# Passing from the first expert layer to the second: the last visit's results taken from PSUM by one-hot products

### Which function is being tuned?

```python
def _moe_ref(x, w_gate, w_noise, noise, w1, w2):        # N, D, E, F = 1536, 320, 8, 1024
    noisy_logits = x @ w_gate + np.log1p(np.exp(x @ w_noise)) * noise
    top2 = np.argpartition(-noisy_logits, 2, axis=1)[:, :2]
    ...
    for e in range(E):
        for k in range(2):
            mask = top2[:, k] == e
            h = np.maximum(x[mask] @ w1[e], 0.0)
            out[mask] += top2_w[mask, k, None] * (h @ w2[e])
    return out

def _moe2_ref(x, domain_probs, w1, w2):                 # E = 4
    p = domain_probs / (domain_probs.sum(-1, keepdims=True) + 1e-09)
    for e in range(E):
        h = np.maximum(x @ w1[e], 0.0)
        out += p[:, e:e + 1] * (h @ w2[e])
    return out
```

### What was edited?

What it does:

- Visit 7, the last fixed one, leaves its results in the four pY banks. ScalarE copies them as fp32r high halves and VectorE subtracts to give low halves (`y_hi`, `y_lo`).
- TensorE multiplies both halves by one-hot matrices `sel_t`, one for each tile of slots, into four banks (`last_bank`), one for each token tile of block 0: 32 products. They stand ahead of the branch on the count of visits.
- ScalarE copies each bank to `XB` with the tokens' weight for that expert. VectorE adds the other results, gathered by `near`, with weights that are zero where the result is the last visit's.
- GpSimd issues the eight gathers of block 0 once visits 0 to 6 are stored and all slots beyond them are zeroed; the zero fill covers the last fixed visit's slots too.
- The rows of block 0 are turned into six banks (`pS`) in place of two, two token tiles at a time.
- The one-hot matrices, places and weights are made by VectorE as extra work in visits 1 to 3. The loops over visits 2 to 7 on ScalarE and VectorE are written out.

```diff
@@ constants and tiles
+        sel_t = sb("sel_t", [P, ST, BLOCK], F32R)
+        near = sb("near", [P, 2, BT], U32)
+        near_G = ((G1, G2), (X[:, 4:6, :], X[:, 6:8, :]))
+        XB = X[:, 8:12, :]
+        y_hi = xrows[1][:, :, :].bitcast(F32R)
+        y_lo = [t[:, 0:XD] for t in (HH[0], HH[1], HL[0], HL[1])]
+        pS = ((pT[0], pT[1], pY[0]), (pY[1], pY[3], pY[2]))
+        last_bank = (pH[0], pH[1], pT[0], pT[1])
@@ sync
-            for v in range(MUST, V1):
+            for v in range(MUST - 1, V1):
                 sp.dma_start(ys[v * SLOT:(v + 1) * SLOT, :]...
@@ gpsimd
-            pool.wait_ge(rt_dest, 1)
-            pool.wait_ge(layer1_out, 1)
+            pool.wait_ge(near_placed, 1)
+            pool.wait_ge(ys_clear, 16 * (V1 - MUST + 1))
+            for q in range(2):
+                pool.wait_ge(ys_out[q], 16 * (MUST // 2 - q) + OUT_CREDIT)
             for hb in range(2 * BLOCKS):
                 if hb == 2:
+                    pool.wait_ge(rt_dest, 1)
+                    pool.wait_ge(layer1_out, 1)
                     pool.wait_ge(x2_ready, 4)
@@ scalar, visit1
+                if last:
+                    for n in range(ST):
+                        act.activation(y_hi[:, n, :], pY[n][:, 0:XD], ACT.Copy).then_inc(yh_done, 1)
                 act.wait_ge(ys_out[q], 16 * j + OUT_CREDIT)
                 for tt in range(2):
+                    if last:
+                        act.wait_ge(yl_done, tt + 1)
                     act.activation(acc[q][:, tt, :], pY[tt][:, 0:XD], ACT.Copy).then_inc(y_copied[0], 1)
@@ scalar, behind the visits
+            def weigh_last(tt):
+                act.wait_ge(last_mm, tt + 1)
+                act.activation(XB[:, tt, :], last_bank[tt][:, 0:XD], ACT.Copy, scale=w_last[:, tt:tt + 1]).then_inc(last_out, 1)
+
+            act.wait_ge(near_weighted, 1)
+            act.wait_ge(x_stored, 16)
+            act.wait_ge(ys_clear, 16 * (V1 - MUST + 1))
+            for tt in range(2):
+                weigh_last(tt)
             store_results(MUST - 1, 1)
-            act.wait_ge(ys_clear, 16 * (V1 - MUST))
+            for tt in range(2, BT):
+                weigh_last(tt)
@@ vector, routing work
+            def pick_slots(tiles):
+                dve.wait_ge(tails, 3)
+                for n in tiles:
+                    r = slice(0, min(P, KEPT - n * P))
+                    dve.tensor_scalar(sel_t[r, n, :], numbers[r, :], row_no[r, n:n + 1], filled[r, n:n + 1], ALU.is_equal, ALU.mult).then_inc(sel_made, 1)
...
+            chores = {0: {STEPS - 1: (spare_visits,)},
+                      1: {STEPS - 3: (slot_numbers,), STEPS - 1: (token_places,)},
+                      2: {STEPS - 3: (lambda: pick_slots((0, 1)),), STEPS - 1: (near_places,)},
+                      3: {STEPS - 3: (lambda: pick_slots((2, 3)),), STEPS - 1: (near_weights,)}}
+            for v in range(MUST):
+                visit1(v, v // 2, v % 2, last=v == MUST - 1, chores=chores.get(v, {}))
@@ vector, behind the branch
-            for hb in range(2):
-                mix_half(hb, 2 * hb, hb, reused=False)
-                prep(1, hb, 0, hb * HALF)
+            for tt in range(BT):
+                near_1, near_2 = (t[:, tt % 2, :] for t in near_G[tt // 2])
+                dve.wait_ge(last_out, tt + 1)
+                dve.wait_ge(gathered[tt // 2][tt % 2], 32)
+                dve.scalar_tensor_tensor(out=near_1, in0=near_1, scalar=w_rest[:, 0, tt:tt + 1], in1=XB[:, tt, :], op0=ALU.mult, op1=ALU.add).then_inc(mix, 1)
+                dve.wait_ge(mix, tt + 1)
+                dve.scalar_tensor_tensor(out=XB[:, tt, :], in0=near_2, scalar=w_rest[:, 1, tt:tt + 1], in1=near_1, op0=ALU.mult, op1=ALU.add).then_inc(x2_ready, 1)
...
@@ tensor
+            pe.wait_ge(sel_made, ST)
+            for tt in range(BT):
+                for n in range(ST):
+                    r = slice(0, min(P, KEPT - n * P))
+                    for m, y in enumerate((y_hi[:, n, :], y_lo[n])):
+                        if tt == 0:
+                            pe.wait_ge((yh_done, yl_done)[m], n + 1)
+                        ins = pe.matmul(last_bank[tt][:, 0:XD], sel_t[r, n, tt * P:(tt + 1) * P], y[r, :], start=(n + m == 0), stop=(n + m == ST))
+                ins.then_inc(last_mm, 1)
             pe.wait_ge(rt_tiles, 2)
@@ tensor, start of layer 2
-            pe.wait_ge(layer1_out, 1)
             pe.wait_ge(hl_done[1], H_CREDIT)
             pe.sem_inc(y_added, ADD_CREDIT)
 
-            pe.wait_ge(x2_ready, 2)
-            prep(1, 0, xrows[0])
+            pe.wait_ge(last_out, BT)
+            for n in range(2):
+                pe.wait_ge(y_copied[n], 2 * MUST + COPY_CREDIT)
+            for half in range(2):
+                pe.wait_ge(x2_ready, 2 * half + 2)
+                for k in range(3):
+                    for n in range(2):
+                        ins = turn(pS[half][k][:, n * P:(n + 1) * P], XB[:, 2 * half + n, :], k)
+                    ins.then_inc(tr_mm[1], 1)
             pe.wait_ge(wl_done[1], PIECES + 3)
             pe.wait_ge(xl_done[1], 3)
             up(1, 0, 0, 0, HALF, inc=False)
-            pe.wait_ge(x2_ready, 4)
-            prep(1, 1, xrows[1], (0, 1))
             up(1, 1, 0, 0, HALF, inc=False)
-            prep(1, 1, xrows[1], (2,))
```

More of the change, by code:

```diff
@@ L156, in build @@
         mix, x2_ready = sem("mix"), sem("x2_ready")
+        sel_made, near_placed, near_weighted, yh_done, yl_done, last_mm, last_out, spares_out = (
+            sem(n) for n in ("sel_made", "near_placed", "near_weighted", "yh_done", "yl_done", "last_mm", "last_out", "spares_out"))
         H_CREDIT, YMM_CREDIT, ADD_CREDIT, OUT_CREDIT, COPY_CREDIT = 2, 2, BT, 16, 2
@@ L253, in build @@
         cf = sb("cf", [1, 1])
+        numbers = sb("numbers", [P, BLOCK])
+        sel_t = sb("sel_t", [P, ST, BLOCK], F32R)
+        row_no, filled = (sb(n, [P, ST]) for n in ("row_no", "filled"))
+        free_to = sb("free_to", [P, 1])
+        of_last, of_rest, place, part_of = (sb(n, [P, 2, BT]) for n in ("of_last", "of_rest", "place", "part_of"))
+        w_rest, w_last2 = (sb(n, [P, 2, BT]) for n in ("w_rest", "w_last2"))
+        w_last = sb("w_last", [P, BT])
+        near = sb("near", [P, 2, BT], U32)
[3 more added lines that the diff above has]
+        y_lo = [t[:, 0:XD] for t in (HH[0], HH[1], HL[0], HL[1])]
         moe_ps = ExitStack()
@@ L285, in pair_of_results @@
         def pair_of_results(hb):
-            return (acc[1][:, 0:2, :], acc[1][:, 2:4, :]) if hb == 1 else (G1, G2)
+            return near_G[1] if hb == 1 else near_G[0]
         @block.sync
@@ L477, in _ @@
                 pool.memset(f32(XH[n][HB:P, 2, :]), 0.0).then_inc(tails, 1)
+            pool.wait_ge(tails, 2)
+            pool.iota(numbers[:, :], pattern=[[1, BLOCK]], base=0, channel_multiplier=0, allow_small_or_imprecise_dtypes=True).then_inc(tails, 1)
             pool.wait_ge(rt_rows, 1)
@@ L505, in _ @@
                         gather(v + 2)
-                pool.nop()
-            pool.wait_ge(rt_dest, 1)
-            pool.wait_ge(layer1_out, 1)
+                pool.wait_ge(spares_out, 1)
+            pool.wait_ge(near_placed, 1)
+            pool.wait_ge(ys_clear, 16 * (V1 - MUST + 1))
+            for q in range(2):
+                pool.wait_ge(ys_out[q], 16 * (MUST // 2 - q) + OUT_CREDIT)
             for hb in range(2 * BLOCKS):
                 if hb == 2:
+                    pool.wait_ge(rt_dest, 1)
+                    pool.wait_ge(layer1_out, 1)
                     pool.wait_ge(x2_ready, 4)
@@ L520, in _ @@
                         pool.indirect_dma_start(out=G[:, tt, :], out_offset=None, in_=ys,
-                                                in_offset=bass.IndirectOffsetOnAxis(ap=dest[:, k, t:t + 1], axis=0)).then_inc(gathered[hb == 1][tt], 16)
+                                                in_offset=bass.IndirectOffsetOnAxis(ap=(dest if hb >= 2 else near)[:, k, t:t + 1], axis=0)).then_inc(gathered[hb == 1][tt], 16)
                 if hb in (4, 5):
@@ L631, in store_results, with visit1 @@
                 act.dma_start(ys[bass.ds(v * SLOT, SLOT), :].rearrange("(t p) d -> p t d", p=P), acc[q][:, :, :]).then_inc(ys_out[q], 16)
-            def visit1(v, j, q, another=None, owed=True):
+            def visit1(v, j, q, last=False, owed=True):
                 for s in range(STEPS):
@@ L639, in visit1 @@
                         split_hi(0, 1 - q, v + 1, (s,))
-                    if s in ROUNDS1 and another is None:
+                    if s in ROUNDS1 and not last:
                         prep(0, v + 1, 1 - q, 0, ROUNDS1[s])
-                    elif s in ROUNDS1:
-                        with act.If(another):
-                            prep(0, v + 1, 1 - q, 0, ROUNDS1[s])
                 act.wait_ge(y_mm[0], step(v, STEPS - 1) + 1 + YMM_CREDIT)
+                if last:
+                    for n in range(ST):
+                        act.activation(y_hi[:, n, :], pY[n][:, 0:XD], ACT.Copy).then_inc(yh_done, 1)
```

(80 more changed lines are left out.)

### What did one profiled run look like?

One profiled execution on the slowest core, in us unless ns is written; L12 is line 12 of the kernel. 1 busy time (PEld: TensorE's weight loads), 2 busy tenths in 40 slices (PEclk: granted clock), 3 DMA queues, 4 the chain that ended last, 5 costly groups with the idle time before them and its releaser, 6 DMA issues.

```text
span 712.9 us, 11459 instructions
## 1 busy us (share of the span) xinstructions
PE 680.1 (95%) x4265; PEld 623.2 (87%) x4265; DVE 384.0 (54%) x634; ACT 285.3 (40%) x486; POOL 102.4 (14%) x144
## 2 busy tenths in 40 slices
PE   9999989999999999997389999999999999999997
PEld 7888976999999999997388989888898898898886
DVE  6677764666644754752345545546445554454422
ACT  5545533555443654552143423324334343242311
POOL 7433202522022020000512002011100001000000
PEclk9999999999999999999599999999999999999999
DMA  6347551755544758711473425234243253332001
GB/s 226 113 112 191 192 171 38 224 164 156 168 138 128 203 156 309 265 37 39 134 225 114 130 67 166 88 111 148 88 128 88 74 146 108 108 98 65 0 0 37
DMA packets 28665, 91.85 MB, mean 129 GB/s; under 512 B 4656, under 2 KB 10800, under 8 KB 28624
## 3 DMA queue, kind: packets, MB, share of 16 engines
q1 hardware_dynamic: 21328, 75.57, 35.2%
q0 software_dynamic: 3072, 10.49, 5.1%
q10 hardware_dynamic: 4224, 5.24, 2.0%
HBM read 76.87 MB, written 14.42 MB: 128 GB/s over the span
## 4 chain that ended last, share of the span: by engine, by line
PE 91%; DVE 3%; issue 2%; DMA 2%; ACT 1%; POOL 1%; DVEq 0%; ACTq 0%; POOLq 0%
PE pY L1270 13%; PE pY L1272 13%; PE pY L1271 12%; PE pH L1255 10%; PE pH L1256 9%; PE pH L1257 9%; PE pH L1262 5%; PE pH L1260 5%; PE psYa L1142 3%; PE psD L1057 2%; PE pH L1206 2%; PE pT L1232 1%; PE psS L1077 1%; PE psYa L1162 1%; DVE PM L760 1%
## 5 line engine op out<-in xcount | busy, mean ns | idle before, releaser
L626 ACT ACTIVATE h_hi<-pH 128x512 fp32r<-128x512 f32 x160 | 95.7, 598 | 273.8 <-PE pH L1262 268.6
L947 DVE SCALAR_TENSOR_TENSOR h_lo<-pH,h_hi 128x512 fp32r<-128x512 f32 x160 | 110.5, 691 | 164.1 <-ACT h_hi L626 160.2
L1270 PE MATMUL pY<-w_hi,h_hi 128*128 128x320 f32 x608 | 189.0, 311 | 2.3 <-DVE h_lo L947 1.7
L1272 PE MATMUL pY<-w_hi,h_lo 128*128 128x320 f32 x608 | 187.5, 308 | 0.0
L1271 PE MATMUL pY<-w_lo,h_hi 128*128 128x320 f32 x608 | 187.5, 308 | 0.0
L1255 PE MATMUL pH<-x_hi,w_hi 128*128 128x512 f32 (+3 forms) x324 | 123.8, 382 | 3.7 <-issue 2.3
L746 DVE TENSOR_TENSOR w_lo<-stage,w_hi 128x1024 fp32r<-128x1024 f32 (+1 forms) x80 | 108.5, 1358 | 28.0 <-ACT w_hi L553 27.8
L1270 PEld LDWEIGHTS pY<-w_hi,h_hi 128*128 128x128 f32 x608 | 114.1, 188 | 10.4 <-issue 5.3
L1256 PE MATMUL pH<-x_lo,w_hi 128*128 128x512 f32 (+3 forms) x324 | 120.8, 373 | 0.0
L1257 PE MATMUL pH<-x_hi,w_lo 128*128 128x512 f32 (+3 forms) x324 | 120.4, 372 | 0.0
L1271 PEld LDWEIGHTS pY<-w_lo,h_hi 128*128 128x128 f32 x608 | 114.1, 188 | 3.3
(11 more groups left out here) (216 smaller groups left out, 640.3 us busy)
## 6 DMA issues: line engine op xcount, KB each, us to landing
stage<-in_w SPq DMA_DIRECT2D x40, 640.0 KB, 4.6
stage<-in_w SPq DMA_DIRECT2D x40, 512.0 KB, 3.6
stage<-in_w SPq DMA_DIRECT2D x40, 256.0 KB
results_by_slot<-acc ACTq DMA_DIRECT2D x8, 640.0 KB, 3.3
results_by_slot<-X SPq DMA_DIRECT2D x8, 640.0 KB, 8.6
qk<-in_qk_t SPq DMA_DIRECT2D x16, 240.0 KB
kv<-in_kv_n SPq DMA_DIRECT2D x8, 480.0 KB
og<-in_o_n SPq DMA_DIRECT2D x2, 960.0 KB, 6.2
```

The source lines that it names most:

```text
L626: act.activation(HH[s % 2][:, :], pH[s % 2][:, :], ACT.Relu).then_inc(hh_done[layer], 1)
L947: dve.scalar_tensor_tensor(out=HL[s % 2][:, :], in0=pH[s % 2][:, :], scalar=0.0, in1=f32(HH[s % 2][:, :]), op0=ALU.max, op1=ALU.subtract). ...
L1270: pe.matmul(y[:, 0:XD], hh, wh, start=(f == 0), stop=False)
L1272: return pe.matmul(y[:, 0:XD], hl, wh, start=False, stop=(f == NF - 1))
```

### What were the times without the change?

| | before |
|---|---|
| median of 3 runs | 715.22 us (714.48 to 716.89) |
| profiled execution | 714.77 us, span 712.9 us |
| TensorE busy | 680.1 us (95%) |
| VectorE busy | 384.0 us (54%) |
| ScalarE busy | 285.3 us (40%) |
| GpSimd busy | 102.4 us (14%) |
| mean granted TensorE clock | 0.984 |
| share of the chain that ended last | TensorE 91%, VectorE 3%, issue 2%, DMA 2% |

### What happened to the run time?

Change in run time: -0.52%.

The changed kernel takes 711.25 us (710.66 to 711.99, 5 runs) against 715.22 (714.48 to 716.89): a ratio of 0.9948 with a 95% interval of 0.9931 to 0.9964. That is 4.0 us, where 10.0 were forecast; 711.25 lies above the range.

A forecast was written before the change was run, and what follows sets the result against it. TensorE was taken to bound the kernel, nearly always busy except at the layer change. The turn's 11.3 us gain less 1.3 taken back gave 715.2 - 10.0 = 705.2 us, range 702.0 to 710.0.

The forecast's parts named there:

- the whole cost of code behind the branches, of a falling clock and of the routing work: Deduction from the 11.3 us gained at the layer change: 1.3 us for clock falls, code fetches on three engines and routing.
- 1 us to VectorE's branch: At the layer change, VectorE's branch, formerly hidden in the wait, may add 1 us.
- Takes the store off this path: At the layer change, the store (landing 4.10 us), four gathers and their landing (2.90) leave the chain of waits.
- the next weights can load earlier: Layer 2's next weights can load earlier; counted as nothing.
- The direction: Whole kernel: faster by over 0.3%, with a chance of 0.91.
- The turn: From the last layer-1 product to layer 2's steady down-products: 15.5 us instead of 26.8, so 11.3 us go.
- the last one-hot bank complete at 6.3 us: At the layer change, TensorE's last one-hot bank is complete 6.3 us from the end of layer 1.
- 32 products 0.146 us apart: At the layer change, TensorE makes 32 products of 320 columns, 0.146 us apart, so 4.7 us.
- 10.7: After VectorE's splits of the first transposed half, layer 2 begins near 10.7 us from the end of layer 1.
- 4.5: At layer 2's start, the up-products with their first split add some 4.5 us before the steady down-products.
- The routing work: VectorE's added routing work in visits 1 to 3 mostly fits its idle time; its cost lies within the 1.3 us.
- The strongest rival, stalls in the written-out visits of layer 1: Unrolled visits on ScalarE and VectorE plus routing work stall TensorE some 14 us: about 719 us; slower had chance 0.05.

### Why was the prediction only partly right?

**The main cause.** The change gained 4.0 us and not 10, because TensorE's jump over the code of the spare visits came onto the path. Before, the jump took 3.62 us and was over 11 us before the gathered rows let TensorE go on. Now VectorE's mix waits for a signal behind it, and it takes 6.88 us, since the one 16 KB packet of instructions that moves inside it stands behind a 640 KB store and the next weights' loads: it starts 4.31 us into the jump, and 1.00 us into it when nothing else moves. With the jump made short, by leaving the loop of spare visits out of TensorE's code, the first layer-2 transposition came 8.4 us behind the last layer-1 product in place of 14.8.

**The step that failed.** The prediction took the whole cost of code behind the branches, of a falling clock and of the routing work as 1.3 us, and gave 1 us to VectorE's branch. The branch to ask about was TensorE's. VectorE's took 0.07 us behind a register load of 0.55, TensorE's 6.88. The kernel before had that cost in its trace, as a branch record of 3.62 us on TensorE's sequencer, hidden; the prediction looked at busy time and at the chain, where what is hidden does not show.

**The second miss.** "Takes the store off this path" was true of the data and false of the order of instructions. ScalarE still waited for the store's landing before layer 2's first relu, and GpSimd before it cleared the accumulator. Both were hidden behind the jump. With the jump short, the time was 709.33 us; with the accumulator cleared early too, 706.35; with ScalarE freed as well, 703.31. With the jump kept, the early clear gave nothing (711.72), and neither did the clear and ScalarE freed together (713.71).

**The third miss.** That the next weights can load earlier was counted as nothing. They load beside the store and the fetch: the store took 11.5 us to land in place of 4.1, the jump 6.88 in place of 3.62. With the weights held back the jump took 5.12 us and the kernel 710.12; with the store held too the jump took 3.32 and the kernel 710.06; of the 1.9 us by which layer 2's first transposition then came earlier, 1.1 went to TensorE's clock, which stayed at half for longer behind it.

**What was right.** The store, the gathers and their landing left the chain of waits. The direction was right. The turn was forecast at 15.5 us from the last layer-1 product to layer 2's steady down-products, from rows of the kernel before; with jump and store off the path it measured 15.7, and the clock stayed whole. That it came so close is in part luck. The forecast had the last one-hot bank complete at 6.3 us, with 32 products 0.146 us apart; they took 6.9 us in place of 4.7 and were done at 7.8. The 1 us that it gave to VectorE's branch was not paid (0.07), and layer 2's first up-product began at 11.4 where 10.7 had been put; from there to the down-products it was 4.4 where 4.5 had been put. The forecast's last two terms, 10.7 and 4.5, also add up to 15.2 and not to 15.5. The routing work cost nothing that shows: the last layer-1 product came at 333.30 us against 333.82. The strongest rival, stalls in the written-out visits of layer 1, did not occur.

**The sum in the profile.** From the last layer-1 product to the end: 379.1 us before, 375.9 changed (3.2 less), 368.0 with jump, clear and ScalarE's wait off the path (11.1 less; forecast, before the 1.3 us taken back, 11.3). So the 7.9 us between the changed kernel and that one are the jump and the store, together with the clock that fell around the pauses they made; how they divide between jump and clock was not measured.

### What carries over to other kernels?

When a long wait is taken away, list what each engine does in it, the sequencer's branches and register loads too, and price every one as if it stood alone: a far jump hidden behind a wait becomes the new wait. An engine that takes its instructions in order and waits for a store on behalf of another holds up its own work; the wait belongs on the engine that needs the data. Where a jump over much code lies on the path, the branch can be turned so that the usual path runs on without it, which here moved a jump of 3.3 to 3.9 us to the end of the kernel, and it is better away from moments when large transfers run. Moving it earlier only helps if TensorE's clock survives the pause.

### What did the runs show of the hardware?

- A branch on TensorE's sequencer over several hundred instructions took 3.32 us with no other transfer, 3.62 and 3.82 where it began ahead of the store, 5.12 and 5.18 beside a 640 KB store, 6.88 to 7.40 beside the store and the weights. Closing jumps at the kernel's end took 3.26 to 3.86. Over some hundred instructions it took 0.33 us, and not taken 0.08. The Trainium skill gives a compare-and-branch about 108 ns (Advanced Engine Details and Errata, section Control Flow Timing); the branch not taken lies below that here and the near one at three times it, and the far ones measured 30 to 70 times as much.
- With the same 32 products queued ahead of it, and begun at the same distance of 5.3 us behind the last layer-1 product, the far branch took 3.32 us or 6.88, by the transfers alone.
- Each far branch holds one 16 KB instruction packet of 0.9 to 1.4 us and ends 1.3 to 1.5 us behind it. With the DMA engines quiet the packet starts 1.0 us into the branch, behind the store's packets 2.8 us, and beside store and loads 4.3 to 4.8 us. The branches of 0.33 and 0.08 us at the same place hold none.
- A pause of 2.84 us on TensorE was followed by a stretch at a granted clock of 0.50, which made the 32 products behind it 2.9 us longer. In two of that kernel's seven executions the mean granted clock was 0.994 and 0.996, so the fall does not come in every execution. And a pause of 0.62 us ahead of the same products left the clock at 1.00 in the changed kernel and was followed by 0.66 in the profile of the kernel with VectorE's mix moved ahead of its wait; what told the two apart stays open.
- A 640 KB store landed in 3.8 to 4.1 us alone and, where the next weights' loads were issued around it, in 7.8 to 12.1 us.
